# Scores from three float32r products in TensorE's two row halves, transposes of a tile in three banks, and values copied out of PSUM

### What is the reference?

```python
# q, k, v: (2, 8, 1152, 64)
q_pool = q.reshape(B, H, S // 2, 2, D).mean(axis=3)          # 576 pooled queries of each head
scores = q_pool @ k.transpose(0, 1, 3, 2) / np.sqrt(D)       # 576 x 1152
attn = softmax(scores, axis=-1)                              # 1e-09 is added to the row sum
x = (attn @ v).transpose(0, 2, 1, 3).reshape(1152, 512)
h = x @ moe_w_in;  x = np.maximum(0.01 * h, h) @ moe_w_out   # 512 -> 2048 -> 512
h = x @ moe2_w_in; out = (h * np.tanh(softplus(h))) @ moe2_w_out
```

### Which lines change?

Scores: the hi-by-hi, hi-by-lo and lo-by-hi products are made; lo by lo is dropped. Each product has 64 rows, and the two row halves of TensorE take half of the keys each (576, in two pieces of 288), into four banks. The keys come from memory already laid out so, GpSimd's split writes them straight to their place, and the DMAs that moved them are gone. The 18 transposes of a tile go to three banks as one fill, four steps after its scores; VectorE copies one bank out, ScalarE the two others. A step's order on TensorE is now transposes, values, scores. The values' sums are copied out of PSUM by VectorE, and the split of x is made from the copy, by ScalarE and GpSimd, once for each pair. The diff, cut to its core:

```diff
-    PIECE = S // 3
+    PIECE = HK // 2
...
+    LATE = 4
...
-    FIRST_W, EARLY = 2, 7
+    FIRST_W, EARLY = 3, 6
...
-        k_raw = sb(attn, "k_raw", [P, S])
-        k_hi = sb(attn, "k_hi", [P, S])
+        k_raw = sb(attn, "k_raw", [P, 2, HK])
...
-        k_st = sb(attn, "k_st", [P, KS, S], F32R)
+        k_st = sb(attn, "k_st", [P, 2, 2, 2, HK], F32R)
...
+        x_sum = sb(attn, "x_sum", [P, 2, NQ])
...
-            return ps[:, 0:3, 0:PIECE]
-        def fills_at(tile):
-            return [2 * tile, 2 * tile + 1]
-        def keys_of(fill):
-            return [(0, 5), (5, 4)][fill % 2]
-        def fill_at(fill):
-            first, n = keys_of(fill)
-            pair, t = divmod(fill // 2, PT)
-            keys = slice(first, first + n)
+            return ps[:, 0:4, 0:PIECE]
...
+        def half_bank(h):
+            return ps[:, 4 + h, :].rearrange("p (t n) -> p t n", t=KT - 1)
+        def ninth_bank():
+            return ps[:, 6, 0:P]
...
-        VALUES = [(0, 0, 2), (0, 2, 3), (0, 3, 5), (0, 5, 6), (0, 6, 8), (0, 8, 9), (1, 0, 3), (1, 3, 6), (1, 6, 9)]
-        LAST_VALUES = [(0, 0, 3), (0, 3, 6), (0, 6, 9), (1, 0, 9)]
+        VALUES = [(1, 6, 9, 2), (0, 0, 2, 1), (0, 2, 3, 1), (0, 3, 5, 1), (0, 5, 6, 1), (0, 6, 8, 1), (0, 8, 9, 1),
+                  (1, 0, 3, 1), (1, 3, 6, 1)]
+        LAST_VALUES = [(1, 6, 9, 2), (0, 0, 3, 1), (0, 3, 6, 1), (0, 6, 9, 1), (1, 0, 9, 1)]
         STEPS = TILES + len(LAST_VALUES)
         def values_at(step):
-            if step < PT:
-                return None
-            part, a, b = VALUES[step % PT] if step < TILES else LAST_VALUES[step - TILES]
-            return 2 * (min(step, TILES) // PT - 1) + part, a, b
+            part, a, b, late = VALUES[step % PT] if step < TILES else LAST_VALUES[step - TILES]
+            pair = min(step // PT, NPAIR) - late
+            return (2 * pair + part, a, b) if pair >= 0 else None
...
-                sp.dma_start(k_st[0:D, slot, :].bitcast(F32), k_hi[r, :]).then_inc(k_moved[2 * hh], 16)
-                sp.dma_start(k_st[D:P, slot, :].bitcast(F32), k_raw[r, :]).then_inc(k_moved[2 * hh + 1], 16)
...
-                    move_k(n + 1, 0)
-                    move_k(n + 1, 1)
                     move_q(n + 1)
                 if n + 2 < NPAIR:
+                    load_q(n + 2)
                     load_k(n + 2)
-                    load_q(n + 2)
...
-            def hi_of_k(n):
-                pool.wait_ge(k_in, 16 * n)
+            def hi_of_k(n, hh):
+                pool.wait_ge(k_in[hh], 16 * (n + 1))
                 if n == 1:
                     pool.wait_ge(k_first_lo, 2)
-                pool.tensor_scalar(k_hi[:, :].bitcast(F32R), k_raw[:, :], 1.0, 1.0, ALU.mult, ALU.mult)\
+                if n >= 2:
+                    pool.wait_ge(scores_ready, PT * (n - 1))
+                pool.tensor_scalar(k_st[:, n % 2, hh, 0, :], k_raw[:, hh, :], 1.0, 1.0, ALU.mult, ALU.mult)\
                     .then_inc(k_split, 1)
-            def lo_of_k(n, h):
-                c = slice(h * NQ, (h + 1) * NQ)
-                pool.wait_ge(k_split, 3 * n - 2)
-                pool.tensor_tensor(k_raw[:, c].bitcast(F32R), k_raw[:, c], k_hi[:, c], ALU.subtract)\
-                    .then_inc(k_split, 1)
+            def lo_of_k(n, hh):
+                pool.wait_ge(k_split, 4 * (n - 1) + 2 * hh + 1)
+                pool.tensor_tensor(k_st[:, n % 2, hh, 1, :], k_raw[:, hh, :], k_st[:, n % 2, hh, 0, :].bitcast(F32),
+                                   ALU.subtract).then_inc(k_split, 1)
+            def lo_of_x(n):
+                b, dt = divmod(n, DT)
+                c = slice(b * NQ, (b + 1) * NQ)
+                pool.wait_ge(x_hi_done, n + 1)
+                pool.tensor_tensor(x_lo[:, dt, c], x_sum[:, n % 2, :], x_hi[:, dt, c].bitcast(F32), ALU.subtract)\
+                    .then_inc(x_lo_done, 1)
...
-                        hi_of_k(n + 1)
+                        sum_q(n + 1)
                     if t == 1:
+                        hi_of_q(n + 1)
+                    if t == 2:
+                        lo_of_q(n + 1)
+                    if t == 3:
+                        hi_of_k(n + 1, 0)
+                    if t == 4:
                         lo_of_k(n + 1, 0)
-                    if t == 2:
+                    if t == 5:
+                        hi_of_k(n + 1, 1)
+                    if t == 6:
                         lo_of_k(n + 1, 1)
-                    if t == 4:
-                        sum_q(n + 1)
-                    if t == 5:
-                        hi_of_q(n + 1)
-                    if t == 6:
-                        lo_of_q(n + 1)
-                if n == NPAIR - 1 and 3 <= t < 3 + 2 * FIRST_W:
-                    split_w_lo((t - 3) // 2, (t - 3) % 2)
+                if n == NPAIR - 1 and t < 2 * FIRST_W:
+                    split_w_lo(t // 2, t % 2)
+                if t == 4 and n >= 2:
+                    lo_of_x(n - 2)
+            lo_of_x(NPAIR - 2)
             for u in range(FIRST_W, 2 * NF):
+                if u == EARLY:
+                    lo_of_x(NPAIR - 1)
...
+            def copy_of_last(tile):
+                act.wait_ge(p_filled, tile + 1)
+                if groups_over(tile):
+                    act.wait_ge(pv_done, groups_over(tile))
+                act.copy(half_at(tile, 1)[:, 0:KT - 1, :], half_bank(1)).then_inc(last_copied, 1)
+                ninth = ninth_bank().rearrange("p (h n) -> p h n", h=2) if tile % PT == 7 else ninth_bank()
+                act.copy(ninth_at(tile), ninth).then_inc(last_copied, 1)
+            def hi_of_x(n):
                 b, dt = divmod(n, DT)
-                c = b * NQ + first
-                act.wait_ge(pv_done, g + 1)
-                act.copy(x_hi[:, dt, c:c + width], ps[:, 7, 0:width]).then_inc(x_hi_done, 1)
+                act.wait_ge(x_added, 2 * n + 2)
+                act.copy(x_hi[:, dt, b * NQ:(b + 1) * NQ], x_sum[:, n % 2, :]).then_inc(x_hi_done, 1)
...
-                    dve.wait_ge(p_filled, 2 * (tile - NS) + 2)
-                dve.tensor_scalar(prob[:, s, :].rearrange("p (c n) -> p c n", c=3), score_banks(), -QSCALE, None,
+                    dve.wait_ge(p_filled, tile - NS + 1)
+                dve.tensor_scalar(prob[:, s, :].rearrange("p (c n) -> p c n", c=4), score_banks(), -QSCALE, None,
                                   ALU.mult, ALU.min, accum_out=negmax[:, s:s + 1]).then_inc(max_done, 1)
-            def copy_of_five(fill):
-                dve.wait_ge(p_filled, fill + 1)
-                if groups_over(fill // 2):
-                    dve.wait_ge(pv_done, groups_over(fill // 2))
-                dve.tensor_copy(fill_at(fill), fill_from(fill)).then_inc(five_copied, 1)
+            def copy_of_first(tile):
+                dve.wait_ge(p_filled, tile + 1)
+                if groups_over(tile):
+                    dve.wait_ge(pv_done, groups_over(tile))
+                dve.tensor_copy(half_at(tile, 0)[:, 0:KT - 1, :], half_bank(0)).then_inc(first_copied, 1)
...
-            def lo_of_x(g):
+            def copy_of_values(g):
                 n, first, width = group(g)
-                b, dt = divmod(n, DT)
-                c = b * NQ + first
-                dve.wait_ge(x_hi_done, g + 1)
-                dve.tensor_tensor(x_lo[:, dt, c:c + width], ps[:, 7, 0:width], x_hi[:, dt, c:c + width].bitcast(F32),
-                                  ALU.subtract).then_inc(x_lo_done, 1)
+                dve.wait_ge(pv_done, g + 1)
+                if n >= 2 and g % 2 == 0:
+                    dve.wait_ge(x_lo_done, n - 1)
+                dve.tensor_copy(x_sum[:, n % 2, first:first + width], ps[:, 7, 0:width]).then_inc(x_added, 1)
...
+                if 0 <= step - 1 < TILES:
+                    row_max(step - 1)
                 if step == 1:
                     first_k_lo(1)
-                if 0 <= step - 3 < TILES:
-                    copy_of_five(fills_at(step - 3)[0])
-                if 0 <= step - 1 < TILES:
-                    guard_sum(step - 1)
-                    reciprocal(step - 1)
+                if 0 <= step - LATE < TILES:
+                    copy_of_first(step - LATE)
+                if 0 <= step - 2 < TILES:
+                    guard_sum(step - 2)
+                    reciprocal(step - 2)
+                if group_ended(step) is not None:
+                    copy_of_values(group_ended(step))
...
-                        for j in range(2):
-                            pe.wait_ge(k_moved[j], 16 * n)
+                        pe.wait_ge(k_split, 4 * n - 2)
...
-                for bank in range(3):
-                    c = bank * PIECE
-                    todo = [(slot, col, part) for slot, col in parts for part in range(2)]
-                    for i, (slot, col, part) in enumerate(todo):
-                        last = pe.matmul(ps[:, bank, 0:PIECE], q_st[:, n % 2, part, col:col + P],
-                                         k_st[:, slot, c:c + PIECE], start=(i == 0), stop=(i == len(todo) - 1))
```

(159 more changed lines are left out.)

44 lines of the change are left out of this document (14 added, 30 removed).

### What did one profiled run look like?

The page is one execution under the profiler, slowest core; times in us unless marked ns, Lnnn a source line. Parts: engine busy times, 40 slices in busy tenths (PEclk is TensorE's granted clock), DMA queues, the critical chain, the costliest instruction groups (busy, mean ns, idle before and its releaser), DMA issues.

```text
span 683.5 us, 11924 instructions
## 1 busy us (share of the span) xinstructions
PE 653.8 (96%) x4692; PEld 580.7 (85%) x4692; DVE 454.2 (66%) x878; ACT 309.0 (45%) x531; POOL 232.2 (34%) x187
## 2 busy tenths in 40 slices
PE   5889899999999999899999999999899999999997
PEld 5666576766667567899999999999899999999996
DVE  4567677776777671953343336665888888888886
ACT  3456566565656673521121113334644454445443
POOL 2756556565755466960000003665300000000000
PEclk8589999999999999999999999999999999999999
DMA  8653556546365113440000001343000010001001
GB/s 246 192 140 88 160 129 170 144 113 174 77 171 129 44 62 125 149 159 1 1 0 1 1 1 34 128 135 106 0 1 1 2 46 1 1 1 48 0 1 47
DMA packets 17624, 51.76 MB, mean 76 GB/s; under 512 B 2208, under 2 KB 3744, under 8 KB 17568
## 3 DMA queue, kind: packets, MB, share of 16 engines
q1 hardware_dynamic: 17568, 51.00, 25.9%
HBM read 32.11 MB, written 2.36 MB: 50 GB/s over the span
## 4 chain that ended last, share of the span: by engine, by line
PE 81%; DVE 6%; DMA 5%; POOL 2%; issue 2%; SPq 2%; ACT 1%; ACTq 0%; DVEq 0%
PE ps L740 29%; PE ps L770 28%; PE ps L682 12%; PE ps L713 8%; DMA q_st<-q_raw 5%; PE ps L695 4%; DVE prob L528 2%; SPq L250 2%; POOL q_raw L319 1%; POOL prob L338 1%; DVE pT_wide L535 1%; DMA k_raw<-in_k_dram 1%; DVE numer L593 1%; DVE g_lo L599 0%; DVE numer L591 0%
## 5 line engine op out<-in xcount | busy, mean ns | idle before, releaser
L770 PE MATMUL ps<-g_hi,w_st 128*128 128x384 f32 x768 | 213.0, 338 | 7.2 <-DVE x_lo L621 2.9
L740 PE MATMUL ps<-x_hi,w_st 128*128 128x384 f32 x768 | 213.6, 339 | 0.0
L770 PEld LDWEIGHTS ps<-g_hi,w_st 128*128 128x128 f32 x768 | 141.7, 190 | 8.7 <-issue 3.1
L528 DVE TENSOR_SCALAR_CACHE_REDUCE prob<-ps 128x1152 f32<-128x1152 f32 x72 | 97.8, 1358 | 69.8 <-PE ps L682 69.8
L740 PEld LDWEIGHTS ps<-x_hi,w_st 128*128 128x128 f32 x768 | 141.0, 188 | 1.5 <-issue 0.9
L344 POOL TENSOR_TENSOR w_st<-w_raw,w_st 128x512 fp32r<-128x512 f32 x64 | 88.6, 1410 | 149.7 <-ACT w_st L418 149.7
L682 PEld LDWEIGHTS ps<-k_st,q_st 128*128 128x128 f32 x480 | 86.9, 201 | 51.6 <-issue 27.6
L740 PE MATMUL ps<-x_lo,w_st 128*128 128x384 f32 x384 | 130.1, 339 | 0.0
L770 PE MATMUL ps<-g_lo,w_st 128*128 128x384 f32 x384 | 129.5, 337 | 0.0
L682 PE MATMUL ps<-k_st,q_st 128*128 128x384 f32 x480 | 111.0, 372 | 17.5 <-DMA q_st<-q_raw 7.7
L338 POOL TENSOR_SCALAR prob<-prob,recip 128x1152 f32<-128x1152 f32 x72 | 88.5, 1229 | 88.8 <-DVE recip L545 88.8
(11 more groups left out here) (54 smaller groups left out, 599.5 us busy)
## 6 DMA issues: line engine op xcount, KB each, us to landing
w_raw<-in_w_dram SPq DMA_DIRECT2D x32, 512.0 KB, 3.3
q_st<-q_raw SPq DMA_DIRECT2D x28, 288.0 KB, 4.4
v_all<-in_v_dram SPq DMA_DIRECT2D x16, 288.0 KB, 5.7
q_raw<-in_q_dram SPq DMA_DIRECT2D x7, 576.0 KB, 5.2
k_raw<-in_k_dram SPq DMA_DIRECT2D x7, 576.0 KB, 5.9
k_st<-k_hi SPq DMA_DIRECT2D x14, 288.0 KB, 4.8
k_st<-k_raw SPq DMA_DIRECT2D x14, 288.0 KB, 5.3
out_dram<-y_out SPq DMA_DIRECT2D x12, 192.0 KB, 2.0
```

What stands on the lines that cost most here:

```text
L528: dve.tensor_scalar(prob[:, s, :].rearrange("p (c n) -> p c n", c=3), score_banks(), -QSCALE, None, ALU.mult, ALU.min, accum_out=negmax[:, ...
L740: last = pe.matmul(up_bank(u), w_slot(a, ft, kt * P, kt * P + P), (x_hi, x_lo)[b][:, kt, tokens(bk)], start=(kt == 0 and n == 0), stop=(kt ...
L770: last = pe.matmul(down_bank(dt), w_slot(a, ft, DM + dt * P, DM + dt * P + P), (g_hi, g_lo)[b][:, u % NG, :], start=(ft == 0 and n == 0), ...
```

### How long did it take before?

| what | value |
|---|---|
| device time, median of 3 | 680.52 us |
| the profiled execution: its own time / its span | 685.24 us / 683.5 us |
| TensorE matmuls busy | 653.8 us, 96% of the span |
| TensorE weight loads busy | 580.7 us |
| VectorE busy | 454.2 us |
| ScalarE busy | 309.0 us |
| GpSimd busy | 232.2 us |
| 112 to 142 us of the span: TensorE, VectorE, ScalarE, GpSimd busy | 29.09, 21.81, 18.01, 18.57 us of 30.00 |

### What happened to the run time?

The kernel now needs 4.9% less time.

The changed kernel takes 649.65 us (median of 4 runs, 648.99 to 650.31); the kernel before took 681.91 us beside it (4 runs, 680.51 to 687.36). The ratio is 0.951, 95% interval 0.946 to 0.957: 32 us less, inside the forecast range. The profiled executions have spans of 648.2 and 683.5 us, 35.3 us apart; the difference in spans is larger because the profiled execution of before was one of its longer ones.

What follows compares the result with a forecast made beforehand. TensorE was taken to set attention's pace, with a row-maximum loop near 2.8 us beside it. 680.5 - 21 (scores) - 6 (queries' DMA wait) + 2 (end of attention) = 655.5, rounded to 656 us; range 643 to 676 us.

Steps and rivals of the forecast that it cites:

- Scores: Score matmuls in attention: 1.0 us for 1.27 to the next transposes, 0.27 us off each of 80 sets, 21 us.
- The price of two matmuls: One score matmul in each row half, 288 columns, at the same time: three quarters of 0.18 us, about 0.135 us.
- the fixed part of a set: Time of a group of score matmuls beyond its matmuls: 0.2 us, kept in the 1.0 us forecast.
- The sign that halves can overlap: Column halves in attention's 288 value matmuls: 502 ns each, 145 us, in 56.4 us of busy time, read as overlap.
- The wait for the queries' DMA: Scores waited 7.7 us in all; keys' DMAs go and queries are split first, so 6 us come off.
- The row maximum's loop: Scores, row maximum, next scores in attention: near 2.8 us, shortens by the same 0.27 us, so doesn't take the gain back.
- A longer end of attention: The later transpose lengthens the end of attention by about 2 us.
- The strongest other way: Row halves run one after the other: 1.8 us of scores, 0.55 us more, about 720 us; slower by over 1%: 0.13.
- the MLP: The MLP layers after attention, TensorE-bound, were to stay as they are, with no term in the sum.

### Why was the prediction right, and where its sizes were off?

The forecast was 656 us, with 643 to 676 us as its range; 649.65 us were measured. The main cause is the one it named: TensorE sets the pace of attention, and its scores got shorter because the two row halves stream at the same time, so that three products take 1728 columns for 2304. Measured, a set of scores (the score matmuls of one tile for one head; ten to the nine tiles of two heads, 80 in all) takes 0.90 us to the next transposes where it took 1.27; with all twelve matmuls in one half, nothing else changed, a set takes 0.79 us more and the kernel 720.65 us. With the scores alone put back to 128 rows, 3.49 of the 4.82 us by which the two heads of a pair got shorter are gone again.

- **Scores, 21 us forecast at 0.27 us for each of 80 sets.** The price of two matmuls, one in each half, was right: 0.135 us forecast, 0.132 measured. Off was the fixed part of a set, taken over as 0.2 us: it fell from 0.23 to 0.11 us, and a tile's transposes from 0.70 to 0.65 us. The set lost 0.35 to 0.37 us, not 0.27. The 3.49 us of a pair of heads are 0.35 us a set, or 28 us on 80 sets at the full clock. Behind it: in the kernels with 128-row scores the weight loads of the transposes stand idle for 19 to 20 us in all before they start, with 64-row scores for 1.7 us. The Trainium skill, in "TensorEngine Tiling (Array Packing)", Tiling Modes, Key Properties, says that a change of the tiling mode drains the engine; that agrees with the 19 to 20 us.
- **The sign that halves can overlap.** The forecast read it from the 288 value matmuls, whose lengths add up to 145 us in 56.4 us of busy time. That by itself doesn't show it, since the ends are modelled: the 480 score matmuls of 128 rows, which have no halves, add up to 179 us (372 ns each) in 111.0 us, and start one by one, 0.17 to 0.18 us apart. The conclusion was right; what shows it are the starts two at a time, 3 ns apart, and the run with one half.
- **Which part of the change it is.** The product left out is worth 2.66 us of a pair of heads (with low-by-low put back, 28.02 us for 25.36), the row halves with the same four products 0.83 us, the waits and all the rest 1.33 us; together the 4.82 us. The halves are what makes leaving it out pay: stacked in 128 rows, the fourth product rode along for no columns.
- **The wait for the queries' DMA, 6 us forecast.** All 7.7 us of it went, 1.28 us for each of six pairs. The reason had been put as two, the keys' DMAs gone and the queries split first. Only the second is shown: with the queries split late again, and still no moves of keys, 19.1 us of wait came back and the kernel took 671.89 us. From the last split of the queries to the end of their moves it takes 7.5 us, with the keys' moves in the kernel (before) and without.
- **The row maximum's loop, forecast to shorten by as much as the scores.** It shortened by the 0.27 us named, from 2.80 to 2.53 us from one set to the next, but scores and transposes shortened by 0.4 us, so the loop is now the longer of the two where a step has only four value instructions: those start at 122.71 us and the next scores at 123.69, 0.98 us where 0.83 us were enough before. Three such steps make half a microsecond of a pair of heads.
- **A longer end of attention, 2 us forecast.** It isn't there: from the last pair's set of two heads to the first down projection the kernel took 30.6 us before and 29.4 us after. The change put nothing later there: the transposes come four steps after their scores instead of three, but the scores now stand last in a step, so on TensorE five tiles' transposes follow that set in both kernels.
- **The strongest other way, halves one after the other, 720 us.** Forced into one half, the kernel took 720.65 us. The price of a matmul was right (0.135 us forecast, 0.133 measured), the total partly by luck: against the kernel before, a pair of heads grew by 3.08 us, 25 us on eight, where the forecast had 44 us on 80 sets, less 6 of wait; most of the other 10 us goes with 47.8 us at the lower clock at the start for 27.3. In the kernels run here all twelve matmuls went one after the other only where they asked for the same rows.

What was left out of the sum: the cold start, the first stretch in which TensorE was granted its lower clock. Cut both traces where the first 192-column products with the values start after 16 of the 72 tiles. At the full clock these tiles would save about 6 us (an estimate, 16 ninths of the 4.82 us of a pair of heads less 1.28 us of wait); 3.7 us were saved (63.89 and 60.18 us). TensorE ran at the lower clock until 44.7 us, before until 38.8 us, and the ninth and tenth steps took 8.49 us after (36.59 to 45.08) and 6.26 us before (40.52 to 46.78). And the MLP, forecast to stay, took about 1.4 us less from its first down projection on (406.75 and 405.30 us), with one dip of the clock to half for 3.4 us where it had two before.

### What carries over to other kernels?

Where a contraction has 64 rows and TensorE is the limit, count columns, not products: stacking pieces to fill 128 rows makes terms free that aren't needed, while two row halves let you drop one, if consecutive matmuls go to different halves (here also to different banks; whether that is needed wasn't tried). Price the change of row mode as well: here scores and transposes of one mode saved 0.12 us a set beside the 0.25 us of the columns. When steps get shorter, look at what arrives once per round; with the queries in their old place, more than half of the gain went (2.8 of 4.9 per cent).

### What did the runs show of the hardware?

**Matmuls of the two row halves don't start in program order.** With six score matmuls of the upper half issued ahead of six of the lower, the lower's first was at the latest the fourth to start, and transposes started ahead of scores that stand before them. The Trainium skill, in "TensorE: Matmul & The Clock Gate", Part 3, The mechanism, says that matmuls start in strict program order; the measurement decides here, and between halves they didn't. It isn't as good as alternating: the lower half started 0.38 us after the upper, and a set, transposes and values took 3.05 us for 2.68 us. How far ahead a matmul can start wasn't tried.

**The length of the cold start moves from trace to trace, and the time with it.** The kernel before, the kernel after and the one with 128-row scores alone, in that order, TensorE's busy time and granted clock (third number of a line after the stretch) in stretches of 8 us:

```profile
24.00:32.00 8.00, 7.38 (x50) 0.50 0.65 150
32.00:40.00 8.00, 7.46 (x53) 0.58 0.46 104
40.00:48.00 8.00, 6.63 (x62) 1.00 0.69 194
```

```profile
24.00:32.00 8.00, 6.49 (x78) 0.50 0.78 198
32.00:40.00 8.00, 6.90 (x74) 0.50 0.45 150
40.00:48.00 8.00, 7.89 (x78) 0.71 0.01 3
```

```profile
24.00:32.00 8.00, 6.95 (x55) 0.68 0.75 203
32.00:40.00 8.00, 5.80 (x72) 1.00 0.49 147
40.00:48.00 8.00, 7.86 (x80) 1.00 0.01 3
```

0.50 is the lower level, 1.2 GHz, 1.00 the upper, 2.4 GHz. Each kernel fell to it between 11 and 16 us, after TensorE had waited for the first row maxima, and stayed there for 27.3, 30.7 and 13.7 us; a step of the first head pair takes 3.3 us in it in the kernel after, and 2.5 to 3.0 us outside with values on top. So a few microseconds of a total belong to this, and the head pairs at the full clock are the better measure. There is one trace of each kernel, and runs of the same kernel differ too (13 runs of the kernel before on one chip took 682.67 to 692.10 us, with mean granted clocks from 0.985 to 0.968), so the length isn't shown to be the kernel's own. What decides it wasn't tried.

**A dip of the clock has a price.** From the first down projection on, the MLP's matmuls are the same in all seven kernels. They took 403.9 us where the granted clock stayed at 1.00 (halves issued in turn, four products), 405.2 and 405.3 us with one dip to 0.50 for 3.4 us (scores with 128 rows, the kernel after), and 406.6 to 406.8 us with two, or one twice as long (queries split late, all in one half, the kernel before): 1.4 us for each 3.4 us.

**A wait can cost more than its length.** With the queries split late, TensorE waited 2.62 us at 126.01 us; the eight value instructions behind it took 2.83 us instead of 1.51, and the granted clock from 127 to 131 us was 0.57. Of the six waits in the six head pairs, four were followed by such a dip and two, of 2.62 and 2.70 us, were not.
